# Zero products ahead of the first codes, the first q and k in halves, and later steps for two helpers

### Which function is being tuned?

```python
q_bits = (np.einsum('bhsd,dk->bhsk', q, proj) > 0)        # 6 bits, the same for k
mask = q_bucket[:, :, :, None] == k_bucket[:, :, None, :]
scores = np.where(mask, scale * q @ k.T, -1e9)
attn = exp(scores - max) / (sum + 1e-9);  x = attn @ v      # 16 heads, S=768, D=64
xk = mu_k * x + (1 - mu_k) * x_prev                        # xr likewise
x = sigmoid(xr @ w_r) * (relu(xk @ w_k) ** 2 @ w_v)
h = relu(x @ w_in); u, v = halves(h)
out = (u * (w_spatial @ norm(v) + b_spatial)) @ w_out
```

### Which lines change?

Thirteen matmuls on a zeroed tile are put ahead of the first codes on TensorE, into a bank that is not yet used; the zeroing of that tile comes first in the set-up. The first head's q and k come in two halves, and ScalarE rounds both, each as it lands (VectorE rounded the second). TensorE's first products wait for each half alone. Head 1's bit products go from the step of score tile 0 to that of score tile 1, with the two code products at tiles 2 and 3 as before. The four first_lower subtractions on VectorE go to later tiles than their first_upper.

```diff
--- before.py
+++ after.py
@@ -25,6 +25,7 @@
 MIX_AHEAD = 13
 VALUE_SLICES = 3
 BEGUN = (3, 2, 2, 2)
+WARM_UP = 13
 
 
 def need(eng, sem, count):
@@ -210,6 +211,7 @@
         set_up = sem("set_up")
         first_hi = sem("first_hi")
         first_lo = sem("first_lo")
+        first_loaded = [sem("first_loaded0"), sem("first_loaded1")]
         splits = sem("splits")
         v_splits = sem("v_splits")
         codes_done = sem("codes_done")
@@ -286,17 +288,23 @@
 
         def code_slots(h):
 
-            return (2, 3) if h < 4 else (3, 5)
+            return (1, 2) if h == 1 else (2, 3) if h < 4 else (3, 5)
 
         def code_step(s):
 
+            if s == 0:
+                return n_heads, 0
             head = 1 + s // 4 if s < 2 * T else s // T + 2
-            first = 4 * (head - 1) if head < 4 else T * (head - 2)
+            first = max(4 * (head - 1), 1) if head < 4 else T * (head - 2)
             return head, s - first
 
         def first_tile(s):
 
             return {TILES - 4: 0, TILES - 2: 1, TILES: 2, TILES + 1: 3}.get(s, KT)
+
+        def first_tile_lower(s):
+
+            return {TILES - 2: 0, TILES: 1, TILES + 1: 2, TILES + 2: 3}.get(s, KT)
 
         def placed_by(h):
 
@@ -393,10 +401,12 @@
 
                 sp.dma_start(wv_raw[:, c, :], w_v[c * P:(c + 1) * P, :]).then_inc(wv_loaded, 16)
 
-            sp.dma_start(raw[0:D, 0, :], q_t[0:1, :, :].rearrange("h d s -> (h d) s")).then_inc(loaded[0], 16)
+            for c in range(2):
+                cols = slice(c * HALF, (c + 1) * HALF)
+                sp.dma_start(raw[0:D, 0, cols], q_t[0:1, :, cols].rearrange("h d s -> (h d) s")).then_inc(first_loaded[c], 16)
             sp.dma_start(pick_raw[:, :, :], consts[0:ZR, 0:2 * P].rearrange("p (n j) -> p n j", n=2)).then_inc(const_loaded, 16)
             sp.dma_start(set_bits[:, :], consts[:, 3 * P:3 * P + 2]).then_inc(counts_loaded, 16)
-            sp.wait_ge(loaded[0], 32)
+            sp.wait_ge(first_loaded[1], 32)
             load(1)
             sp.dma_start(ident[:, :], consts[:, 2 * P:3 * P]).then_inc(ident_loaded, 16)
             load_v(0)
@@ -453,7 +463,7 @@
             def split_qk(h):
 
                 b, s = h % 2, SPLITS * (h - 1)
-                pool.wait_ge(loaded[b], 32 * (h // 2 + 1))
+                pool.wait_ge(loaded[b], 32 * ((h + 1) // 2))
                 pool.tensor_scalar(raw[:, b, :], raw[:, b, :], scale[:, 0:1], 1.0, ALU.mult, ALU.mult).then_inc(splits, 1)
                 if h >= 2:
                     pool.wait_ge(misc_ready, MISC_USES * (h - 2) + 1)
@@ -609,10 +619,10 @@
             def first_bits():
 
                 pe.wait_ge(z_ready, Z_READY)
-                pe.wait_ge(first_hi, 2)
                 halves_of = [slice(c * HALF, (c + 1) * HALF) for c in range(2)]
                 upper, lower = slice(0, D), slice(D, P)
                 for c in range(2):
+                    pe.wait_ge(first_hi, c + 1)
                     pe.matmul(turn[0][0:D, 0:HALF], z_w[:, 1, c, upper], part_hi[:, 0, halves_of[c]], start=(c == 0), stop=False)
                     pe.matmul(turn[0][0:D, 0:HALF], z_w[:, 1, c, lower], part_hi[:, 0, halves_of[c]], start=False, stop=False)
                 for c in range(2):
@@ -713,6 +723,9 @@
                 for n, (a, c) in enumerate(((wa_hi, xm_hi), (wa_hi, xm_lo), (wa_lo, xm_hi))):
                     pe.matmul(banks[g][:, 0:HALF], a[:, cols], c[:, k, :], start=(k == 0 and n == 0), stop=False)
 
+            pe.wait_ge(set_up, 2)
+            for n in range(WARM_UP):
+                pe.matmul(o_ps[:, 0:HALF], bits[1][:, 0:P], bits[1][:, :], start=True, stop=True)
             pe.wait_ge(set_up, SET_UP)
             first_bits()
             first_codes_products()
@@ -823,7 +836,9 @@
 
         @block.scalar
         def _(act):
-            act.dma_start(raw[D:P, 0, :], k_t[0:1, :, :].rearrange("h d s -> (h d) s")).then_inc(loaded[0], 16)
+            for c in range(2):
+                cols = slice(c * HALF, (c + 1) * HALF)
+                act.dma_start(raw[D:P, 0, cols], k_t[0:1, :, cols].rearrange("h d s -> (h d) s")).then_inc(first_loaded[c], 16)
             act.dma_start(z_raw[:, :, :], proj).then_inc(z_loaded, 16)
 
             def lower_projection(h):
@@ -894,8 +909,10 @@
 
             act.wait_ge(set_up, SET_UP)
             act.activation(warm[:, :], below_zero[:, :], ACT.Exp)
-            act.wait_ge(loaded[0], 32)
-            act.activation(part_hi[:, 0, 0:HALF], raw[:, 0, 0:HALF], ACT.Copy, scale=scale[:, 0:1]).then_inc(first_hi, 1)
+            for c in range(2):
+                cols = slice(c * HALF, (c + 1) * HALF)
+                act.wait_ge(first_loaded[c], 32)
+                act.activation(part_hi[:, 0, cols], raw[:, 0, cols], ACT.Copy, scale=scale[:, 0:1]).then_inc(first_hi, 1)
             act.wait_ge(first_hi, 2)
             act.activation(xk[0][0:D, :], part_hi[D:P, 0, :].bitcast(F32), ACT.Copy).then_inc(k_placed, 1)
             act.activation(yk[0][0:D, :], part_hi[D:P, 0, :].bitcast(F32), ACT.Copy).then_inc(k_placed, 1)
@@ -999,12 +1016,12 @@
                 ins.then_inc(set_up, 1)
                 n_set[0] += 1
 
+            for n in range(2):
+                done_setup(dve.memset(bits[1 - n][:, :], 0.0))
             done_setup(dve.memset(scale[0:D, :], -SCALE))
             done_setup(dve.memset(scale[D:P, :], 1.0))
             done_setup(dve.memset(sign[0:D, :], -1.0))
             done_setup(dve.memset(sign[D:P, :], 1.0))
-            for n in range(2):
-                done_setup(dve.memset(bits[n][:, :], 0.0))
             done_setup(dve.memset(below_zero[:, :], -2.0 ** -126))
             done_setup(dve.memset(minus_half[:, :], -0.5))
             done_setup(dve.memset(sum_guard[:, :], SOFTMAX_EPS))
@@ -1015,8 +1032,6 @@
                 dve.tensor_tensor(bits[h % 2][0:ZR, :], code_bank(MISC_USES * h)[0:ZR, 0:HALF], minus_low[0:ZR, :], ALU.is_gt).then_inc(misc_free, 1)
 
             dve.wait_ge(set_up, SET_UP)
-            dve.wait_ge(loaded[0], 32)
-            dve.tensor_scalar(part_hi[:, 0, HALF:S], raw[:, 0, HALF:S], scale[:, 0:1], None, ALU.mult).then_inc(first_hi, 1)
             dve.wait_ge(z_ready, 2)
             dve.wait_ge(z_loaded, 16)
             dve.tensor_scalar(z_w[:, 0, :, 0:ZR], z_raw[:, :, :], sign[:, 0:1], None, ALU.mult).then_inc(z_ready, 1)
@@ -1024,9 +1039,9 @@
             dve.tensor_scalar(z_w[:, 1, :, 0:ZR], z_raw[:, :, :], sign[:, 0:1], None, ALU.mult).then_inc(z_ready, 1)
             dve.scalar_tensor_tensor(z_w[:, 1, :, D:D + ZR], z_raw[:, :, :], sign[:, 0:1], z_w[:, 0, :, 0:ZR].bitcast(F32),
                                      ALU.mult, ALU.subtract).then_inc(z_ready, 1)
-            dve.wait_ge(first_hi, 2)
             for c in range(2):
                 cols = slice(c * HALF, (c + 1) * HALF)
+                dve.wait_ge(first_hi, c + 1)
                 dve.scalar_tensor_tensor(part_lo[:, 0, cols], raw[:, 0, cols], scale[:, 0:1], part_hi[:, 0, cols].bitcast(F32),
                                          ALU.mult, ALU.subtract).then_inc(first_lo, 1)
             dve.wait_ge(const_loaded, CONST_LOADS)
@@ -1106,8 +1121,8 @@
                     dve.wait_ge(mu_loaded, 32)
                     dve.tensor_scalar(one_minus_mu[:, :], mu[:, :], -1.0, 1.0, ALU.mult, ALU.add).then_inc(mu_ready, 1)
                     dve.wait_ge(mu_ready, 1)
-                if first_tile(s) < KT:
-                    first_lower(first_tile(s))
+                if first_tile_lower(s) < KT:
+                    first_lower(first_tile_lower(s))
             dve.sem_inc(x2_done, 1)
             for i in range(KT, 2 * KT + 1):
                 if i < 2 * KT:
```

### What does the profiler show before the change?

The page is one execution under the profiler, slowest core; times in us unless marked ns, Lnnn a source line. Parts: engine busy times, 40 slices in busy tenths (PEclk is TensorE's granted clock), DMA queues, the critical chain, the costliest instruction groups (busy, mean ns, idle before and its releaser), DMA issues.

```text
span 553.5 us, 9334 instructions
## 1 busy us (share of the span) xinstructions
PE 538.2 (97%) x3182; PEld 516.5 (93%) x3182; DVE 354.7 (64%) x611; ACT 320.6 (58%) x680; POOL 282.2 (51%) x266
## 2 busy tenths in 40 slices
PE   4999999999999999899999999999999999999998
PEld 2899999999999999898999999999989998889996
DVE  4799999999999999769597643642123462134440
ACT  4899999999999998655646544443013312224112
POOL 5777889998999899557082000001996540000000
PEclk9999999999999999999999999999999999999999
DMA  6867787888888551123000000000420001100002
GB/s 158 209 148 184 179 208 199 206 199 201 201 206 198 133 116 30 30 54 128 1 1 1 1 0 0 0 0 8 193 76 1 1 1 57 58 1 0 1 19 96
DMA packets 24462, 48.43 MB, mean 88 GB/s; under 512 B 6220, under 2 KB 8676, under 8 KB 24420
## 3 DMA queue, kind: packets, MB, share of 16 engines
q1 hardware_dynamic: 24196, 47.67, 32.9%
q10 hardware_dynamic: 224, 0.22, 0.1%
HBM read 23.84 MB, written 3.19 MB: 49 GB/s over the span
## 4 chain that ended last, share of the span: by engine, by line
PE 90%; DVE 4%; ACT 2%; issue 2%; POOL 1%; DMA 1%; DVEq 0%; ACTq 0%; POOLq 0%
PE st L705 24%; PE turn L705 21%; PE o_ps L696 12%; PE st L668 12%; PE turn L681 11%; PE o_ps L705 6%; DVE k_lo L1128 1%; PE turn L640 1%; PE st L714 1%; PE turn L649 1%; DMA raw<-in_k_t 1%; PE turn L638 1%; DVE shifted L1074 1%; PE turn L641 1%; DVE row_min L1048 0%
## 5 line engine op out<-in xcount | busy, mean ns | idle before, releaser
L1048 DVE TENSOR_REDUCE row_min<-st 128x1 f32<-128x768 f32 x96 | 91.4, 952 | 15.7 <-PE st L668 15.7
L1054 DVE TENSOR_TENSOR turned_lo<-turn,turned_hi 128x384 fp32r<-128x384 f32 x192 | 97.2, 548 | 3.3 <-ACT turned_hi L870 3.3
L870 ACT ACTIVATE turned_hi<-turn 128x384 fp32r<-128x384 f32 x192 | 84.0, 491 | 13.6 <-PE turn L681 11.6
L857 ACT ACTIVATE prob<-st,row_min 128x768 f32<-128x768 f32 x96 | 87.5, 911 | 4.7 <-DVE row_min L1048 4.3
L681 PE MATMUL turn<-ident,prob 128*128 128x128 f32 x576 | 78.7, 272 | 1.3 <-DVE turned_lo L1054 1.3
L696 PE MATMUL o_ps<-turned_hi,v_pair 128*128 128x384 f32 x192 | 72.9, 380 | 1.0 <-DVE o_sb L1063 1.0
L681 PEld LDWEIGHTS turn<-ident,prob 128*128 128x128 f32 x576 | 68.6, 140 | 5.0 <-DVE turned_lo L1054 1.5
L696 PE MATMUL o_ps<-turned_lo,v_pair 128*128 128x384 f32 x192 | 64.6, 336 | 0.0
L527 POOL TENSOR_SCALAR x_hi<-x_t 128x384 fp32r<-128x384 f32 x16 | 9.2, 577 | 103.3 <-PE st L705 92.1
L668 PE MATMUL st<-xk,xq 128*128 128x384 f32 x192 | 51.4, 349 | 2.4 <-ACT xk L909 1.4
L668 PE MATMUL st<-yk,yq 128*128 128x384 f32 x192 | 50.7, 345 | 0.0
(11 more groups left out here) (219 smaller groups left out, 1391.2 us busy)
## 6 DMA issues: line engine op xcount, KB each, us to landing
raw<-in_q_t SPq DMA_DIRECT2D x16, 192.0 KB, 4.4
v_raw<-in_v SPq DMA_DIRECT2D x16, 192.0 KB, 4.4
o_moved<-o_sb SPq DMA_DIRECT2D x16, 192.0 KB, 2.5
recip_b<-recip_rows SPq DMA_DIRECT2D x16, 192.0 KB, 4.6
raw<-in_k_t SPq DMA_DIRECT2D x15, 192.0 KB, 4.4
xk<-part_hi SPq DMA_DIRECT2D x15, 192.0 KB, 3.1
xq<-part_hi SPq DMA_DIRECT2D x15, 192.0 KB, 3.5
yk<-part_hi SPq DMA_DIRECT2D x15, 192.0 KB, 3.8
```

The source lines that it names most:

```text
L857: act.activation(prob[:, g % T, :].rearrange("p (c k) -> p c k", c=2), st[g % 2][:, :, 0:HALF], ACT.Exp, scale=-1.0, bias=row_min[:, t:t + ...
L870: act.activation(turned_hi[:, u % 3, n * HALF:(n + 1) * HALF], turn_bank(2 * u + n)[:, 0:HALF], ACT.Copy).then_inc(hi_done, 1)
L1048: dve.tensor_reduce(row_min[:, g % T:g % T + 1], st[g % 2][:, :, 0:HALF], AX_XY, ALU.min).then_inc(min_done, 1)
L1054: dve.tensor_tensor(turned_lo[:, u % 3, cols], turn_bank(2 * u + n)[:, 0:HALF], turned_hi[:, u % 3, cols].bitcast(F32), ALU.subtract).then ...
```

### What were the times without the change?

| what | before |
|---|---|
| median time | 554.87 us |
| profiled execution | 555.35 us, span 553.5 us |
| PE busy | 538.2 us (97%) |
| DVE busy | 354.7 us (64%) |
| ACT busy | 320.6 us (58%) |
| POOL busy | 282.2 us (51%) |
| chain that ended last | PE 90%, DVE 4%, ACT 2%, issue 2% |
| granted TensorE clock, 0 to 40 us | 1.00 in every stretch of 4 us |
| first half of q and k of head 0 rounded on ACT from | 4.53 us |
| first matmul | 5.77 us |

### Did it help?

About level: a run takes 0.44% less time than it did.

The changed kernel takes 552.61 us (median of 20 runs, 551.70 to 554.05), the one before 555.09 us in the same runs (554.73 to 555.73). The ratio is 0.9956, with a 95% interval of 0.9949 to 0.9963: faster by 2.5 us, half of the 4.9 us that were forecast. The kernel after also spreads over 2.35 us, the one before over 1.00. Times of single instructions in what follows are from the one profiled execution of each kernel, and the start of the same kernel can differ by some half a microsecond from one execution to the next.

A forecast was written before the change was run, and what follows sets the result against it. It took chains of waits across engines to set the pace at the start and end of attention, TensorE's own work between. Gains of 3.0 and 1.9 us sum to 4.9, so 554.87 becomes 550.0 us, range 548.2 to 552.2.

The forecast's parts named there:

- the 4.9 us that were forecast: Whole kernel: 3.0 us from the start plus 1.9 us from the end of attention, taking 554.87 to 550.0 us.
- 3.0 us from the start: Start of attention: score tile 2 starts near 12.9 us instead of 15.96, bounded by GpSimd's split for head 1.
- 1.9 from the late subtractions: End of attention, VectorE: later subtractions remove 2.15 us, counted as 1.9 because a new collision with GpSimd may take some back.
- the loads in halves and the earlier projections: Start: these save perhaps 0.5 us up to the low parts; GpSimd's split for head 1 ends at about 12.2 us.
- The costs that the prediction took for one matmul at the start: TensorE's start: 0.42 us each in the first bits, 0.26 later; zero products bring the faster pace, about 1 us.
- the 2.15 us of wait and excess: End of attention, VectorE: 0.45 us waiting for ScalarE, 1.16 excess on a subtraction and 0.54 waiting again, all removed.
- Between the two places TensorE is continuously busy, so the head start should be kept: Stretch between start and end of attention: head start kept unless GpSimd's splits, moving only 0.5 us, come late for heads 1 and 2.
- The strongest way to the slower side: Last heads' output scaling waits for four subtractions, value weights late, warm-up delays first bits: gain lost, 555.5 us; slower 0.02.
- The sum that gave 550.0 us: Whole kernel: 3.0 + 1.9 = 4.9 us, and 554.87 - 4.9 = 550.0 us.

### Why was the prediction wrong: a true head start, handed back in the next stage?

**What made the kernel faster.** Two things that were both expected. At the start, head 1's bit products no longer stand between score tiles 0 and 1 on TensorE, nor ScalarE's minus_low ahead of the first exponential, and the zero products let the first matmuls start 0.173 us apart instead of 0.32. Score tile 2 starts at 13.74 instead of 15.96 us, and the last tiles of attention are 2.39 us ahead. At the end of attention, VectorE's subtraction of 1.72 us and its waits for ScalarE no longer delay the row minima, another 2.49 us. With the late subtractions put back the kernel took 553.02 us, with them alone in the kernel before 553.84, without the zero products 553.31, against 552.61 for the whole change and about 555.0 before.

**The sum at the end of attention was right, its terms less so.** The prediction had 3.0 us from the start and 1.9 from the late subtractions; the traces show 2.39 and 2.49, in sum 4.88. That the sum came out is luck: one term was too large by 0.6 and the other too small by 0.6, and the start alone differs by half a microsecond between executions. The start was smaller because it was supposed that the loads in halves and the earlier projections would move GpSimd's split for head 1 forward by half a microsecond. The split ended at 12.88 us, 0.2 later than before. Two loads ahead of z_raw on ScalarE's queue delayed its issue from 1.34 to 2.24 us, and VectorE waited for it until 5.04, so the low parts ended at 6.80 and not ahead of 6.72. This is read from the traces; no run undoes the half loads alone. The costs that the prediction took for one matmul at the start, 0.42 and 0.26 us, are recorded times that overlap; by the distance between starts they are 0.32 and 0.173 us, and their difference, on which the gain of the zero products rests, is nearly the same. The subtractions were worth more than the 2.15 us of wait and excess that had been counted; with them alone in the kernel before they gave 2.38 us at the same place. Where the rest comes from is not shown.

**The step that failed: "Between the two places TensorE is continuously busy, so the head start should be kept".** That looked only between the two places of the change and put what comes behind the second one at nothing. There follows the first channel mixing, where TensorE waits for k_lo, a product of VectorE. VectorE runs there beside GpSimd's splits of w_v, and its subtractions cost 1.65 us each instead of 0.55. This chain doesn't move forward with TensorE by the full lead. Ahead by 4.88 us at the end of attention, the kernel was ahead by 3.77 at the first square and by 3.43 at the last k_lo that TensorE waits for. TensorE's idle time there grew from 1.1 to 2.5 us. That this is where the lead went is shown by lightening GpSimd's work: with the lower parts of five slices of w_v set to zero in place of the subtraction, in both kernels, the waits for k_lo vanish and the change is worth 4.39 us (552.77 against 548.38), of 4.50 us at the end of attention.

**Most of the handed-back time comes with the late subtractions themselves.** GpSimd's last two output scalings wait for all four. Put later, the first of them meets VectorE's first mixing sums, which take 1.64 instead of 1.14 us. That makes VectorE miss the gap ahead of the second scaling, and its next two slow steps take 2.06 and 2.60 us where the kernel before had 2.21 and 1.85: over the five steps, 7.48 instead of 6.38 us. With the late subtractions alone the same steps took 1.64, 2.04 and 2.62 us, and 2.98 us of lead became 1.89; with the changed start alone 1.14, 2.20 and 1.84, and 2.13 became 1.81. The strongest way to the slower side, named in the prediction, was that the output scaling would come late through those subtractions. That coupling was real. It took back 1.1 us, not all. The remaining 0.3 us is seen in the traces of all five kernels with the changed start and of none with the old: VectorE waits there 0.46 us for ScalarE ahead of one square. Why is not explained.

The Trainium skill, "SBUF — State Buffer", section "Who interferes with whom", says that a VectorE instruction with two SBUF inputs contends with a GpSimd instruction that reads SBUF, but not with one that only writes it, by an exclusive lock. The traces agree: k_lo, with two SBUF inputs, takes 1.65 us beside GpSimd's subtraction and 0.55 where a memset stands in its place.

**The clock took the rest, in some executions.** Nothing of this was in the prediction. In the profiled execution the granted clock fell to the lower level right behind TensorE's waits for k_lo, for about 3.2 us, and ten matmuls 0.32 us apart instead of 0.173 cost 1.5 us. The five executions at a clock of 1.000 took 551.70 to 551.97 us, 3.3 under the kernel before, which is near the 3.43 us of lead; the median of the 20 is 0.9 us worse. With idle products in the four gaps the kernel took 551.95 us, and its five executions spread over 0.44 us instead of 2.35. So the slow executions seem to need the gaps; that each of them had its fall at this place is inferred, as only one was profiled. The Trainium skill, "TensorE: Matmul & The Clock Gate", section "HAM oscillation — how this bites in real kernels", says that in its case a wait of TensorE ahead of each step re-throttles it. This trace agrees in direction, with waits of 1.09 us at most. But the same 2.5 us of idle time, in the kernel without the zero products at the start, lowered the clock in none of six executions, so the idle time alone doesn't decide it.

**The terms together.** 4.9 us of head start, less 1.45 for the next stage, less 0.9 for the clock in the median execution, is the measured 2.5. The sum that gave 550.0 us had both later terms at nothing. The two halves of the change alone, the late subtractions and the new start, gave 1.1 and 2.0 us. They add up to 3.1 and not to 2.5, so each alone hands back less than the whole.

### What carries over to other kernels?

A head start is worth what the next wait leaves of it: follow the chain through the first stage behind the change, and look above all for engines that work there beside one another, whose pace is set by each other and not by the start. Moving an operation out of one chain moves everything that waits for it. Here GpSimd waited for the fourth subtraction, and its next operations met VectorE's at the wrong time. Cost a small set of waits by the distance between starts and not by the idle time in the profile. In the kernel before, TensorE's steps of three matmuls started 1.13 us apart instead of 0.52, so its waits for k_lo cost 2.0 us, where the idle time says 1.1.

### What did the runs show of the hardware that was not expected?

- Before the first fall of the clock the record shows 1.00 although matmuls start 0.32 us apart, the pace of 1.2 GHz (from 5.77 to about 17 us in the kernel before, from 6.23 to 15.4 us in the one without zero products). The granted clock at a kernel's start is read from the starts of matmuls.
- The zero products bring the faster pace (0.173 us apart) by the first codes, at 5.84 to 6.41 us, in three of the four profiled executions; in the one of the kernel with the filled gaps matmuls were still 0.32 us apart until 6.9 us. It can also be lost again before it is needed: in that same execution the clock was 0.57 on average from 10 to 14 us, and in the one with the late subtractions put back 0.50 from 12 to 14.
- The kernels with TensorE's longest waits for k_lo don't all lose the clock behind them. Without zero products, six executions of six and, with the late subtractions alone, ten of eleven kept a mean of 1.00, with 2.5 and 2.2 us of idle time in their profiles; of the changed kernel's 20, five did, nine had a mean of 0.994 or lower, and the profiled one, at 0.997, shows the fall there. What ties this to the start is open.
- The same start differs from one execution to the next by half a microsecond: the first codes' first matmul moved from 5.84 to 6.41 us between two kernels that are the same up to there, by VectorE's wait for z_raw, and the kernel before and the one with the late subtractions alone, neither with zero products, were 0.6 us apart in the last tiles of attention because the clock rose at different times.
